# Four retention chunks ahead of the feed-forward part instead of five, eight inside its first tile, and weights issued in front of a step's inputs

**Profile.** The page is one execution under the profiler, slowest core; times in us unless marked ns, Lnnn a source line. Parts: engine busy times, 40 slices in busy tenths (PEclk is TensorE's granted clock), DMA queues, the critical chain, the costliest instruction groups (busy, mean ns, idle before and its releaser), DMA issues.

```text
span 585.4 us, 7524 instructions
## 1 busy us (share of the span) xinstructions
PE 576.4 (98%) x2858; PEld 477.5 (82%) x2858; DVE 252.0 (43%) x392; ACT 179.5 (31%) x261; POOL 33.7 (6%) x32
## 2 busy tenths in 40 slices
PE   6999999999999999999999999999999999999997
PEld 5988888888788888888888888888888888888886
DVE  2677565552532332655564733232433332433331
ACT  0263434452534332655554411110310110310112
POOL 2714230000000000000000000000000000000000
PEclk9999999999999999999999999999999999999999
DMA  8555442231000000033223000000100000100001
GB/s 316 223 183 211 127 182 73 74 106 37 0 1 0 1 0 0 1 107 107 78 101 109 0 1 0 1 0 1 72 0 0 0 0 0 72 0 0 0 0 72
DMA packets 11827, 33.05 MB, mean 56 GB/s; under 512 B 1312, under 2 KB 1312, under 8 KB 11808
## 3 DMA queue, kind: packets, MB, share of 16 engines
q1 hardware_dynamic: 11808, 32.78, 16.0%
HBM read 29.63 MB, written 3.15 MB: 56 GB/s over the span
## 4 chain that ended last, share of the span: by engine, by line
PE 97%; DMA 1%; ACT 1%; SPq 0%; DVE 0%; issue 0%
PE psum L577 30%; PE psum L579 29%; PE psum L578 29%; PE psum L525 2%; PE psum L565 2%; PE psum L541 2%; PE psum L554 2%; DMA qk_lead<-qk_in 1%; ACT lin L369 0%; DVE lin L451 0%; ACT lin L367 0%; SPq L267 0%; ACT lin L365 0%; ACT stage L386 0%; SPq L273 0%
## 5 line engine op out<-in xcount | busy, mean ns | idle before, releaser
L577 PE MATMUL psum<-x_hi,w_low 128*128 (+1 forms) x288 | 113.2, 393 | 0.2
L577 PE MATMUL psum<-g_hi,w_low 128*128 128x512 f32 x288 | 112.9, 392 | 0.0
L579 PE MATMUL psum<-x_hi,w_low 128*128 (+1 forms) x288 | 112.1, 389 | 0.0
L578 PE MATMUL psum<-x_lo,w_low 128*128 (+1 forms) x288 | 112.1, 389 | 0.0
L579 PE MATMUL psum<-g_hi,w_low 128*128 128x512 f32 x288 | 112.1, 389 | 0.0
L578 PE MATMUL psum<-g_lo,w_low 128*128 128x512 f32 x288 | 112.1, 389 | 0.0
L371 ACT ACTIVATE lin<-psum,three 128x512 f32<-128x512 f32 x48 | 33.1, 691 | 217.2 <-PE psum L579 208.3
L454 DVE SCALAR_TENSOR_TENSOR lin<-lin,psum 128x512 f32<-128x512 f32 x48 | 33.0, 687 | 115.8 <-ACT lin L371 115.8
L451 DVE SCALAR_TENSOR_TENSOR lin<-psum,lin 128x512 f32<-128x512 f32 x48 | 33.1, 689 | 109.3 <-ACT lin L369 109.3
L577 PEld LDWEIGHTS psum<-x_hi,w_low 128*128 128x128 f32 x288 | 54.1, 188 | 13.1 <-DVE lin L451 1.1
L577 PEld LDWEIGHTS psum<-g_hi,w_low 128*128 128x128 f32 x288 | 54.0, 188 | 12.2 <-issue 1.2
(11 more groups left out here) (56 smaller groups left out, 570.6 us busy)
## 6 DMA issues: line engine op xcount, KB each, us to landing
stage<-weights_in SPq DMA_DIRECT2D x32, 512.0 KB, 3.4
qk<-qk_in SPq DMA_DIRECT2D x16, 256.0 KB, 3.4
kv<-kv_in SPq DMA_DIRECT2D x6, 512.0 KB, 3.7
out_t<-stage SPq DMA_DIRECT2D x12, 256.0 KB, 2.2
qk_lead<-qk_in SPq DMA_DIRECT2D x8, 256.0 KB, 7.2
kv_lead<-kv_in SPq DMA_DIRECT2D x4, 512.0 KB, 7.7
table<-table_in SPq DMA_DIRECT2D x1, 518.0 KB, 5.9
kv<-kv_in SPq DMA_DIRECT2D x2, 256.0 KB, 6.9
```

What stands on the lines that cost most here:

```text
L577: pe.matmul(to, w[0], x[0], start=start, stop=False)
L578: pe.matmul(to, w[0], x[1], start=False, stop=False)
L579: return pe.matmul(to, w[1], x[0], start=False, stop=stop)
```

**Starting point.**

- median of 3 runs: 587.08 us (586.01 to 587.58)
- profiled execution: 587.17 us, span 585.4 us
- TensorE matmul (PE) busy: 576.4 us, 98% of the span
- VectorE (DVE) busy: 252.0 us, 43%
- ScalarE (ACT) busy: 179.5 us, 31%
- GpSimd (POOL) busy: 33.7 us, 6%
- DMA: 33.05 MB, mean 56 GB/s

**Reference program.**

```python
# B, H, S, D = 2, 8, 768, 64
gamma = 1.0 - 2.0 ** (-5.0 - np.arange(H))
for t in range(S):
    state = gamma * state + einsum('bhd,bhe->bhde', k[:, :, t], v[:, :, t])
    y[:, :, t] = einsum('bhd,bhde->bhe', q[:, :, t], state) / sqrt(D)
x = y.transpose(0, 2, 1, 3).reshape(1536, 512)
# layer 1: w_in 512 x 2048, w_out 2048 x 512
h = x @ w_in;  x = (maximum(h, 0) + log1p(exp(-abs(h)))) @ w_out
# layer 2, with its own weights
h = x @ w_in;  x = (h * clip(h + 3, 0, 6) / 6) @ w_out
```

**Modification.**

`EARLY`, the number of chunks ahead of the first tile, goes from 5 to 4. Chunk 4 takes its banks and its buffer for probabilities by the rule of the chunks in the tile: its scores lie in banks 4 and 7 (before 0 and 1), its update in 4 (before 2) and its result in 7 (before 4). Its scores are still issued ahead of the tile, before chunk 3's `renew`, and wait until `x_ready` counts 3. Its other matmuls are issued in step 0 of the tile, which has no `score` any more. Chunks 5 to 11 each come one step later. The weight splits in the lead come one chunk earlier on ScalarE, and one earlier on VectorE. On the DMA queue each weight slot is issued in front of the loads for the step's chunk, and slot 2 in front of those for chunk 5.

```diff
-EARLY = FIRST + 1
+EARLY = FIRST
...
             def load_qk(g):
-                if g >= EARLY + 1:
+                if g >= FIRST + 2:
...
             def load_kv(g):
-                if g >= EARLY + 1:
+                if g >= FIRST + 2:
...
             load_kv(4)
+            next_weights(2)
             load_qk(5)
             load_kv(5)
-            next_weights(2)
             for f in range(NF - AHEAD):
-                if EARLY + 1 + f < CHUNKS:
-                    load_qk(EARLY + 1 + f)
-                    load_kv(EARLY + 1 + f)
                 next_weights(f + AHEAD)
+                if FIRST + 2 + f < CHUNKS:
+                    load_qk(FIRST + 2 + f)
+                    load_kv(FIRST + 2 + f)
...
             for g in range(EARLY):
                 round_x(g)
-                if g >= 2:
-                    split_hi(g - 2, g % 2, g - 2)
+                if g >= 1:
+                    split_hi(g - 1, (g - 1) % 2, g - 1)
...
                 renew_state(g)
-                if g >= FIRST - 1:
-                    split_lo(g - (FIRST - 1), (g - (FIRST - 1)) % 2, g - (FIRST - 1))
+                if g >= 2:
+                    split_lo(g - 2, g % 2, g - 2)
                 rest_of_x(g)
-            split_lo(EARLY - (FIRST - 1), (EARLY - (FIRST - 1)) % 2, EARLY - (FIRST - 1))
+            mask_scores(EARLY)
+            split_lo(EARLY - 2, EARLY % 2, EARLY - 2)
             step(0, 0, 0)
-            mask_scores(EARLY)
             step(1, 1, 0)
...
                     pe.wait_ge(probs_ready, 2 * (g - 1))
-                if g >= EARLY:
+                if g == EARLY:
+                    pe.wait_ge(x_ready, g - 1)
+                if g > EARLY:
                     pe.wait_ge(x_ready, g)
                     pe.wait_ge(state_ready, updates(g - 1))
...
             score(0)
-            for g in range(FIRST):
+            for g in range(EARLY):
                 score(g + 1)
...
                 read_out(g)
-            renew(FIRST)
-            read_state(FIRST)
-            read_out(FIRST)
 
             first_tile = slice(0, TB)
             pe.wait_ge(x_ready, FIRST)
+            pe.wait_ge(state_ready, updates(FIRST - 1))
             to_hidden(0, 0, first_tile, 0)
             to_hidden(0, 0, first_tile, 1)
             for f in range(NF):
                 g = EARLY + f
-                if g < CHUNKS:
+                if f > 0 and g < CHUNKS:
                     score(g)
```

**Forecast.** TensorE was taken to bound the kernel, busy 10.00 of 10.00 us from 20 to 30 us. The terms 1.4 + 1.4 + 0.1 + 0.15, about 3.1 us on 587.1, gave 590.2 us, range 588.6 to 592.2.

**After the run.** Change in run time: +0.76%.

The changed kernel takes 591.52 us (median of 4 runs, 591.07 to 591.91), the kernel before 586.91 us in the same comparison (586.01 to 587.58). The ratio is 1.0076, with a 95% interval of 1.0062 to 1.0089: 4.6 us slower. The profiled execution took 591.19 us, with a span of 589.4 us. When both were timed again beside other kernels, the medians were 590.78 and 587.30 us, a ratio of 1.0064 (1.0051 to 1.0078), that is 3.5 us.

The account below looks back on a forecast made before the run.

Parts of the forecast that it names:

- the first two: Ahead of chunk 4's scores and of the tile: TensorE waits for the rests of chunks 2 and 3, about 1.4 us each.
- the third: In the tile, the third hidden slot follows the second with no scores between: perhaps 0.15 us of wait for the activation.
- the two waits add up: Before chunk 4's scores and before the tile: both stalls count in full, 1.4 + 1.4 us in the sum.
- one more switch between short and wide matmuls: Chunk 4 in the tile: its short matmuls cost one more change to the wide ones, about 0.1 us.
- the weight splits fit ahead of x: On VectorE ahead of the tile: the moved splits fit into its idle time before the rests; no time added.
- the loads have time to spare: On the DMA queue: weights and chunk 5 come in another order, with time to spare; no time added.
- The other side: At both hand-overs: waits shorter than the rows suggest, earlier weights save a little; near 588.0 us; within 0.3%: chance 0.15.

**Why the prediction was right, and which terms were too small.**

**The mechanism.** The main cause of the loss: with one chunk less ahead of the tile, TensorE stands idle where it had used that chunk to cover the rounding of x. In the changed kernel it waits three times where it had not before, by the table of waits 1.5 us, 1.4 us and 0.3 us, 3.2 us together. The prediction named the first two, at 1.4 us each, from the rows of the kernel before: chunk 2 had ended at 23.92 and its rest of x at 25.36, chunk 3 at 28.02 and its rest at 29.46. It named the third too, as a wait for the activation. All three appeared where they were expected.

**That the two waits add up.** They do. With chunk 4's scores put back in banks 0 and 1, only the first wait disappeared, and the distance from chunk 3's scores to the end of the program fell from 569.3 to 567.6 us.

**The terms that were too small.** The prediction added 1.4 + 1.4 for the first two waits, 0.15 for the third and 0.1 for one more switch between short and wide matmuls, 3.1 us. Behind the start of chunk 3's scores the traces lost 3.7 us. By the distances between starts of matmuls the three waits cost 1.58, 1.49 and 0.44 us. Each is 0.1 to 0.2 us more than its entry in the table of waits, which counts from the modelled end of a pipelined matmul. The other 0.2 us is what a chunk in the tile costs beyond one ahead of it: ten chunks ahead of the tile instead of five shortened the same distance by 1.0 us, 0.2 us for each. So the third wait was the term most too small, by 0.3 us, and every other one was low by 0.1 to 0.2.

**The start.** The comparison of medians gave 4.6 us the first time, 3.5 the second, and 2.85 with the start of both kernels filled with matmuls of zeros, while the distance from chunk 3's scores to the end differs by 3.7, 3.6 and 3.7 us in the traces. So what the medians add or lack seems to lie in the start, for which the prediction had no term: the first measured difference is 1.5 us above its sum, 0.6 us in the terms and 0.9 us there. In two traces of the same changed kernel chunk 3's scores began at 20.14 and at 19.77 us, so a part is chance. Whether the queue's order has a share is not shown. The kernel before issues chunk 5's loads at 11.44 us, the changed one at 25.20, and with the start filled only the kernel before waited for chunk 3's loads (1.29 us). That the measured 591.52 us lies in the range of 588.6 to 592.2 is thus owed in part to its width.

**That the weight splits fit ahead of x.** True in the changed kernel, but narrowly: VectorE was idle for 0.19 us ahead of chunk 2's rest of x and for 0.45 us ahead of chunk 3's, and both began right behind the rounding. With chunk 4's scores issued behind chunk 3's own matmuls, which let chunk 3 run earlier, the split took 2.32 instead of 1.22 us beside GpSimd's decay of q, and x waited for it. That kernel took 589.77 us, and 588.32 us once x also came ahead of the split.

**That the loads have time to spare.** True only thanks to the queue's new order, which the prediction passed over in one sentence. With the old order under the changed kernel it took 639.28 us, 52.4 us more than the kernel before, with six waits of about 6 us and a lower granted clock: each weight slot stood on the queue behind a load that waits for a chunk now computed one step later. The new order alone, in the kernel before, changed nothing (ratio 1.0001). It is a repair that the move needs.

**The other side.** That the waits might be shorter than the rows suggest, and the time near 588.0 us, did not happen: rows of a saturated engine, with the end of the producing operation beside its next start, gave both waits to within 0.2 us (1.4 each, against 1.58 and 1.49).

**What to carry to other kernels.**

Before moving work out of a saturated engine's lead, ask what latency it was covering: take the time at which its consumer's operand was ready, subtract the end of the work that stays, and you have the new wait (here 1.4 us twice, against 1.5 and 1.4 in the table of waits). In an in-order queue a transfer that waits for a result holds up all behind it (639.28 us with the old order here, 591.52 with the new), so when a computation moves by one step, look first at which loads stand behind the loads that wait for it. On a shared engine put what the busiest engine waits for ahead of what has slack; one exchange of two operations was worth 1.0 us here. Taking more chunks out of the tile, the opposite of this change, took 1.0 us off: with ten chunks ahead the kernel took 586.34 us, 0.9985 (0.9977 to 0.9994) of the kernel before.

**What the hardware showed beyond the expected.**

**VectorE and GpSimd held each other up.** A weight split on VectorE (two operands in SBUF) that began at 26.86, 0.03 us behind GpSimd's decay of q, took 2.32 us, and GpSimd's next operation, begun at 28.05, took 2.02 us. Alone they took 1.22 and 1.04 us. The rest of x, which reads one operand from PSUM, kept its 0.69 us beside the same GpSimd operation, which kept 1.03:

```profile
27.87 1.03 POOL L339 TENSOR_TENSOR aged<-state,table 128x512 f32<-128x512 f32 x1
27.97 0.69 DVE L445 TENSOR_TENSOR x_lo<-psum,x_hi 128x512 fp32r<-128x512 f32 x1 [1.34 <-ACT x_hi L357]
```

These are rows of the kernel that issues chunk 4's scores behind chunk 3's matmuls and the rest of x ahead of the split; the 2.32 and 2.02 us are of the same kernel with the split first. The Trainium skill, "SBUF — State Buffer", section "SBUF: two separate sides", calls the port pair that these two engines share "an exclusive lock, not a bandwidth split", taken by a VectorE operation with two SBUF inputs against a GpSimd operation that reads SBUF. These rows agree: what is begun second takes the remainder of the first and then its own time, less about 0.15 us. For the split that is 1.24 + 1.22 = 2.46 us against 2.32, for GpSimd's operation 1.13 + 1.04 = 2.17 us against 2.02.

**TensorE's clock fell after a wait of 2.5 us.** With chunk 4 wholly in the tile, TensorE waited 2.5 us in front of it, and the granted clock was 0.50, that is 1.2 GHz, from 30 to 32 us, behind 2 us with 0.15 us of work. That is from one trace, of an execution of 591.70 us; the six others of the same kernel took 588.08 to 589.90, and whether the clock fell in them isn't shown. The waits of 1.5 and 1.4 us of the changed kernel showed no such fall: the granted clock stayed at 1.00 and the next 16 score matmuls took 1.16 us. At the start the clock is low in every trace without the fill: 16 score matmuls took 2.08 us instead of 1.16 behind a load wait of 3.4 to 4.6 us. With eight matmuls of zeros in that wait and two more ahead of the first scores they took 1.16. The Trainium skill, "TensorE: Matmul & The Clock Gate", section "What's actually happening", gives 1.2 GHz for an idle array and 2.4 GHz for a busy one, and these two durations, 2.08 and 1.16 us, fit two such levels. It also says that the moment of the change varies with where the program's first matmul lands, which no run here isolates.

**The record of the granted clock can miss a fall.** It read 1.00 from 10 to 14 us in the kernel before, where those 16 matmuls took 2.08 us, and 0.50 over the same 4 us in the trace of the kernel with the rest of x ahead of the split, with the same 2.08 us. Durations of equal matmuls are the surer sign.
